# An inverse widened first on GpSimd, fp32r mask tiles, operands moved to multiples of 128 bytes, registers read only in the branch

## What was changed

Five things are changed. In a pair, POOL widens the inverse sums before it makes the low part of the next q, where it did so after that and the split of v. The two mask tiles become fp32r and are copied once from fp32 tiles at the start. Three unused tiles (`line_left`, `line`, `line_right`) shift the tiles behind them, so that the large operands begin at multiples of 128 bytes in a partition. `first_sel` shrinks to one column that is broadcast. ACT and DVE read the expert and the parity of a slot inside the branch that needs them, where they read both in every slot.

```diff
-        half_sel = sb("half_sel", [P, P], BF16)
-        mask_diag = sb("mask_diag", [P, MASK_BLOCK], BF16)
+        half_sel = sb("half_sel", [P, P], F32R)
+        mask_diag = sb("mask_diag", [P, MASK_BLOCK], F32R)
+        half_raw, mask_raw = prob["D"][:, 0:P], prob["D"][:, P:P + MASK_BLOCK]
...
+            pool.wait_ge(consts, 7)
+            g.tensor_copy(half_sel[:, :], half_raw).then_inc(consts, 1)
+            g.tensor_copy(mask_diag[:, :], mask_raw).then_inc(consts, 1)
...
             def pair(p, b, *weights):
+                if not is_first(p):
+                    widen(p - 1, 1 - b)
+                    pool.wait_ge(widened, p)
                 if has(p + 1):
                     if not is_first(p):
                         pool.wait_ge(v_split[1], p)
                     low_q(p + 1, 1 - b)
                     pool.wait_ge(q_split, p + 2)
                 split_v(0, p)
-                if not is_first(p):
-                    widen(p - 1, 1 - b)
                 split_weights(p, b, *weights)
                 split_v(1, p)
...
+LINE_LEFT = 32 - (128 + 6 * SLOTS + 7) // 8 * 8 % 32
...
-    return {"x_row": sb("x_row", [P, UNROLL, ROW], F32), "x_hi": sb("x_hi", [P, 2, D], F32R),
+    return {"x_row": sb("x_row", [P, UNROLL, ROW], F32),
+            "line": sb("line", [P, 16], F32), "x_hi": sb("x_hi", [P, 2, D], F32R),
...
                 split = read(act, 3, s, 1)
-                e = read(act, 0, s, E - 1)
-                par = read(act, 1, s, 1)
                 with act.If(split == 1):
+                    e, par = read(act, 0, s, E - 1, False), read(act, 1, s, 1, False)
...
                 split = read(dve, 3, s, 1)
-                e = read(dve, 0, s, E - 1)
-                par = read(dve, 1, s, 1)
                 with dve.If(split == 1):
+                    e, par = read(dve, 0, s, E - 1, False), read(dve, 1, s, 1, False)
...
         table = sb("table", [1, 6, SLOTS], I32)
+        sb("line_left", [P, LINE_LEFT], F32)
+        right("line_right", [P, 24], F32)
         const = {"ident": sb("ident", [P, P], F32)}
```

More of the change, by code:

```diff
@@ L207, in _ @@
             g.memset(ident[:, :], 0.0).then_inc(consts, 1)
-            g.memset(half_sel[:, :], 1.0).then_inc(consts, 1)
-            g.memset(mask_diag[:, :], 0.0).then_inc(consts, 1)
+            g.memset(half_raw, 1.0).then_inc(consts, 1)
+            g.memset(mask_raw, 0.0).then_inc(consts, 1)
             pool.wait_ge(consts, 3)
@@ L212, in _ @@
                             pattern=[[-1, P]], channel_multiplier=1).then_inc(consts, 1)
-            g.affine_select(out=half_sel[:, :], in_=half_sel[:, :], compare_op=ALU.is_ge, fill=0.0, base=0,
+            g.affine_select(out=half_raw, in_=half_raw, compare_op=ALU.is_ge, fill=0.0, base=0,
                             pattern=[[1, P]], channel_multiplier=-MASK_BLOCK).then_inc(consts, 1)
-            g.affine_select(out=mask_diag[:, :], in_=mask_diag[:, :], compare_op=ALU.is_gt, fill=MASKED,
+            g.affine_select(out=mask_raw, in_=mask_raw, compare_op=ALU.is_gt, fill=MASKED,
                             base=0, pattern=[[0, MASK_BLOCK]], channel_multiplier=1).then_inc(consts, 1)
             pool.wait_ge(consts, 6)
-            g.affine_select(out=half_sel[:, :], in_=half_sel[:, :], compare_op=ALU.is_ge, fill=0.0,
+            g.affine_select(out=half_raw, in_=half_raw, compare_op=ALU.is_ge, fill=0.0,
                             base=MASK_BLOCK - 1, pattern=[[-1, P]],
                             channel_multiplier=MASK_BLOCK).then_inc(consts, 1)
+            pool.wait_ge(consts, 7)
+            g.tensor_copy(half_sel[:, :], half_raw).then_inc(consts, 1)
+            g.tensor_copy(mask_diag[:, :], mask_raw).then_inc(consts, 1)
             def low_q(i, b):
@@ L570, in pair @@
                 turn("M1", p, b)
-            pe.wait_ge(consts, 7)
+            pe.wait_ge(consts, 9)
             score_unit("L0", 0, 0)
@@ L705, in each_expert @@
             return x.unsqueeze(1).broadcast_to([1, SLOTS, E])
-        first_sel = sb("first_sel", [P, P], BF16)
+        first_sel = sb("first_sel", [P, 1], BF16)
         first_mask = sb("first_mask", [P, E], F32)
@@ L902, in _ @@
             g.affine_select(out=first_sel[:, :], in_=first_sel[:, :], compare_op=ALU.is_ge, fill=0.0, base=0,
-                            pattern=[[0, P]], channel_multiplier=-1).then_inc(consts, 1)
+                            pattern=[[0, 1]], channel_multiplier=-1).then_inc(consts, 1)
             g.affine_select(out=skip_before[:, :, :], in_=skip_rank[:, :, :], compare_op=ALU.is_gt, fill=float(SLOTS),
@@ L1449, in rank @@
                 if type(i) is int and i == 0:
-                    done = t.matmul(g_ps[:, 3 * E:4 * E], first_sel[:, :], one_hot_b[:, :], start=True, stop=True)
+                    done = t.matmul(g_ps[:, 3 * E:4 * E], first_sel[:, :].broadcast_to([P, P]), one_hot_b[:, :], start=True, stop=True)
                 if type(i) is int and i == TILES - 2:
```

## What the kernel has to compute

```python
# attention, block = 64
scores = scale * q @ k.T;  scores = where(block_i >= block_j, scores, -1e9)
attn = softmax(scores);    x = (attn @ v)            # -> 2304 tokens x 512
# SoLU layer
h = x @ w_in;  solu = h * softmax(h);  x = layer_norm(solu) * g_ln @ w_out
# experts: e = argmax(x @ w_gate)
out[t] = gate_w[t] * sigmoid(x @ w_output_gate)[t, e] * (relu(x @ w1[e]) @ w2[e])
```

## Baseline

| what | value |
|---|---|
| median of 3 runs | 809.95 us (809.71 to 811.11) |
| the profiled execution | 809.57 us, its span 807.4 us |
| PE busy | 729.8 us (90% of the span), 4211 matmuls |
| DVE, ACT, POOL busy | 466.6, 388.8, 243.1 us |
| PE busy from 40 to 320 us (attention) | 259.02 of 280.00 us |
| PE busy from 340 to 560 us (SoLU, first slots) | 209.35 of 220.00 us |
| PE busy from 600 to 780 us (experts) | 173.47 of 180.00 us |

### Profiler output for the unedited kernel

One profiled execution on the slowest core, in us unless ns is written; L12 is line 12 of the kernel. 1 busy time (PEld: TensorE's weight loads), 2 busy tenths in 40 slices (PEclk: granted clock), 3 DMA queues, 4 the chain that ended last, 5 costly groups with the idle time before them and its releaser, 6 DMA issues.

```text
span 807.4 us, 15692 instructions
## 1 busy us (share of the span) xinstructions
PE 729.8 (90%) x4211; PEld 604.3 (75%) x4212; DVE 466.6 (58%) x1149; ACT 388.8 (48%) x830; POOL 243.1 (30%) x246
## 2 busy tenths in 40 slices
PE   3799999999987899999999999889999899989961
PEld 2688777878776788888888877668888788878850
DVE  3878778787863666666666765743511471515223
ACT  3778787887870233423232333253522562626245
POOL 0756657575644313333313111000100100000012
PEclk9999999999999999999999999999999999999985
DMA  6453645445303330101000001764711293516210
GB/s 159 118 148 93 156 102 141 123 119 144 88 18 124 102 118 27 65 26 65 26 13 26 13 27 54 252 250 153 262 53 40 77 322 128 206 69 224 71 42 3
DMA packets 36709, 85.75 MB, mean 106 GB/s; under 512 B 5232, under 2 KB 9328, under 8 KB 36656
## 3 DMA queue, kind: packets, MB, share of 16 engines
q1 hardware_dynamic: 32112, 73.81, 31.1%
q0 software_dynamic: 3680, 9.75, 3.2%
q10 hardware_dynamic: 864, 1.59, 0.5%
HBM read 69.04 MB, written 18.44 MB: 108 GB/s over the span
## 4 chain that ended last, share of the span: by engine, by line
PE 59%; DVE 3%; ACT 2%; issue 2%; ACTq 1%; POOL 0%; DVEq 0%; POOLq 0%
PE ffn_h_ps L1546 13%; PE ffn_h_ps L1514 13%; PE ffn_y_ps L1425 12%; PE ffn_h_ps L1405 11%; PE ffn_ct_ps L1529 2%; PE ffn_g_ps L1440 2%; PE ffn_ct_ps L1414 2%; PE ffn_h_ps L1569 1%; PE ffn_h_ps L1583 1%; PE ffn_h_ps L1484 1%; PE ffn_g_ps L1434 1%; ACT moe_ht_hi L1051 1%; ACTq L787 1%; ACT w_hi L1068 1%; DVE w_raw L1143 0%
## 5 line engine op out<-in xcount | busy, mean ns | idle before, releaser
L961 POOL DMA_INDIRECT out<-moe_y,moe_token x27 | 30.2, 1117 | 262.6 <-ACT moe_y L1057 261.8
L1220 DVE TENSOR_TENSOR moe_ht_lo<-ffn_ct_ps,moe_ht_hi 128x1024 fp32r<-128x1024 f32 x27 | 33.0, 1223 | 89.3 <-ACT moe_ht_hi L1051 89.3
L374 DVE TENSOR_REDUCE att_neg_max<-att_s_ps 128x1 f32<-128x512 f32 (+3 forms) x112 | 58.0, 541 | 42.2 <-PE att_s_ps L479 21.5
L293 ACT CAST att_pt_hi<-att_t_ps 128x512 fp32r<-128x512 f32 (+2 forms) x128 | 58.0, 479 | 46.9 <-PE att_t_ps L503 41.7
L381 DVE TENSOR_TENSOR att_pt_lo<-att_t_ps,att_pt_hi 128x512 fp32r<-128x512 f32 (+2 forms) x128 | 66.6, 541 | 1.8 <-ACT att_pt_hi L293 1.4
L226 POOL TENSOR_TENSOR att_q_st<-att_q_raw,att_q_st 64x1152 fp32r<-64x1152 f32 x15 | 40.0, 2668 | 84.4 <-DVE att_q_st L386 84.4
L1231 DVE TENSOR_TENSOR w_lo<-w_raw,w_hi 128x1024 f32 x48 | 55.6, 1219 | 16.7 <-ACT w_hi L1068 14.7
L1514 PE MATMUL ffn_h_ps<-w_hi,moe_x_hi 128*128 x152 | 61.5, 405 | 4.0 <-DVE w_lo L1231 2.1
L1546 PE MATMUL ffn_h_ps<-w_hi,moe_ht_hi 128*128 x152 | 62.1, 409 | 2.5 <-DVE moe_ht_lo L1220 2.2
L484 PE MATMUL att_s_ps<-att_k_hi,att_q_st 128*128 128x512 f32 (+3 forms) x128 | 50.8, 397 | 12.9 <-DVE att_k_lo L390 12.1
L925 POOL DMA_INDIRECT routed<-ffn_row,ffn_place_u x18 | 18.8, 1046 | 139.4 <-DVE ffn_place_u L1207 122.7
(11 more groups left out here) (258 smaller groups left out, 1978.8 us busy)
## 6 DMA issues: line engine op xcount, KB each, us to landing
w_raw<-in_w SPq DMA_DIRECT2D x64, 512.0 KB, 5.5
att_k_raw<-in_kT SPq DMA_DIRECT2D x32, 288.0 KB, 4.4
att_q_raw<-in_qT SPq DMA_DIRECT2D x32, 288.0 KB, 4.4
moe_x_row<-routed SPq DMA_DIRECT2D x25, 258.0 KB, 3.1
routed<-ffn_padding SPq DMA_DIRECT2D x20, 258.0 KB, 4.7
att_v_raw<-in_v SPq DMA_DIRECT2D x32, 160.0 KB, 2.8
att_w_raw<-in_w_in SPq DMA_DIRECT2D x8, 256.0 KB, 3.9
att_w_raw<-in_w_out SPq DMA_DIRECT2D x8, 256.0 KB, 3.8
```

What stands on the lines that cost most here:

```text
L293: done = nc.scalar.copy(dst(pt_hi), src)
L374: done = v.tensor_reduce(neg_max[:, b, c:c + 1], score[u][:, c0:c0 + min(P * (i + 1), SEQ)], AX_X, ALU.max, negate=True)
L961: g.indirect_dma_start(out, bass.IndirectOffsetOnAxis(ap=token[:, k:k + 1], axis=0), y[:, k % 2], None, bounds_check=TOKENS - 1, oob_is_er ...
L1220: v.tensor_tensor(ht_lo[:, :], ht_ps[:, :], ht_hi[:, :].bitcast(F32), ALU.subtract).then_inc(ht_lo_ready, 1)
```

## Forecast, written ahead of the run

PE was taken to bound the kernel in all three stages. From 810 us, 5.5 us for the widening, 1 us for the reads and 3 us for alignment were subtracted: about 800 us, between 772 and 811 us.

## Timing with the edit

Faster: a run takes 0.74% less time than it did.

Over ten runs of each, the changed kernel took 807.23 us (803.02 to 810.27) and the kernel before 811.25 us (809.71 to 816.6). The ratio is 0.9926 with a 95% interval of 0.9905 to 0.9947: 0.74% faster, 6.0 us, and between 4.3 and 7.7 us by the interval.

The account below looks back on a forecast made before the run.

Parts of the forecast that it names:

- The widening: Attention: POOL's widening put first fits its idle time; 0.37 us gained in each of 15 pairs, 5 to 6 us.
- The masks: Mask matmuls: 4-byte weight loads mostly hidden, put at nothing; up to 9 us lost if 0.07 us each is exposed.
- the bad case: PE's chain: mask weight load exposed, widening's gain turned into the wait for low parts, 817 us; slower given 0.15.
- The reads: ACT and DVE: register reads come off both engines, which matter only in the short tail; 1 us gained.
- The alignment: 512-column matmuls: if misaligned reading makes their excess, 25 to 35 us back, chance a third; 3 us counted as likelier.

## Afterwards

### Why the prediction was right, and which terms were off

The main cause of the 6.0 us is two waits that were taken away: PE's wait for POOL's widened inverse in attention, and register reads in the empty slots, the six at the end that hold no tokens. With the widening put first alone the kernel was 0.40% faster (3.2 us); with the reads moved into the branch alone, 0.30% (2.4 us); with the layout alone or the fp32r masks alone it did not change (ratios 0.9991 and 1.0007, both intervals holding 1). The forecast of 800 us, between 772 and 811, had the direction and the largest cause right, and the gain 4 us too large.

- **The widening: right, a little too large.** The step was that the copy fits into POOL's idle time and that PE's next release is DVE's low part, 0.37 us earlier in each of 15 pairs, 5 to 6 us. PE's wait for the two engines fell from 9.1 to 5.1 us, and a pair from 14.10 to 13.80 us on average: 0.30 us each, 4.4 us by the end of attention. The difference is in the hand-over. Before, PE began 0.05 us after POOL's copy ended (194.86 to 194.91 us); now it begins 0.15 us after DVE's low part (190.98 to 191.13 us). The gain is to be read from start to start of the waiting instruction, not between the ends of two releasers on different engines.
- **The masks: right in sum.** They were put at nothing, with a loss of up to 9 us if their 4-byte weight loads stood exposed by 0.07 us each. The loads went from 96 to 188 ns, and a pair with this alone stayed at 14.09 us. The assumption that they hide held but for two masks of the eight in a pair: behind a matmul of 128 columns they held the next matmul up 0.04 us longer, while four others held it up 0.01 us less than before (behind the last two PE waits anyway). The 817 us named for the bad case is not the sum of its terms: 810 - 1 + 9 is 818 us, or 815 us with the 3 us for alignment.
- **The reads: the right mechanism, under-sized.** The step was "1 us gained", since they matter only in the short tail. The tail gained 2.4 us: from the last large matmul to the end 21.04 us became 18.64 us. One read is about 0.53 us on ACT's sequencer (a load of 0.27 us, a second step of 0.15 us, and the steps between), two of three went away on each of two engines, and the slot is a ring through both, in which each engine waits for the other's output. The forecast gave no working for its 1 us. The trace of the kernel before held a sign of the size: ACT stood idle ahead of its scaling of a slot for 2.0 us in all, three times, marked "issue" (the engine waited for nothing that the profile shows). In the changed kernel this wait is gone.
- **The alignment: wrong.** The prediction counted 3 us and gave a third to 25 to 35 us, because 24 matmuls of 512 columns take 5.4 to 5.6 us where the columns alone at 2.4 GHz take 5.12 us. With all operands at multiples of 128 bytes they take 5.44 and 5.58 us as before. What makes the excess is open: that it is not alignment to 128 bytes is shown, nothing else.

That the time lies inside the range says little, as the range was 39 us wide and its lower part hung on the alignment. It was also partly luck that the sum came out near: the 3 us for the alignment, which brought nothing, and the excess of the widening were partly made up by the reads, which brought more than forecast.

### What to carry to other kernels

An operation on an engine that has idle time belongs in that idle time, right behind its input; what this is worth is the distance to the next releaser of whoever waits, not the whole of the wait that goes away. Register reads from a table cost about half a microsecond each here, on the sequencer, which a profile of busy times does not show; where the engines have no other work, as in empty slots, they set the pace, and then on all engines of the ring at once. A matmul that runs slower than its columns is no evidence for a cause: one run with the suspected cause alone settles it.

### What the runs showed of the hardware

The times of one kernel spread over 1% with nothing changed in it (807.9 to 816.6 us in 35 runs of the kernel before). The traces show one source: stretches of some 3 to 6 us in which TensorE is granted half its clock. Over the ten runs of the changed kernel the time rises, nearly in step, as the mean granted clock falls, from 803.02 us at 0.981 to 810.27 us at 0.968. One such stretch lies in the profiled execution of the kernel before, at the last token-holding slot. Its windows (us, busy times, then PEclk, DMA share, GB/s), and PE's timeline there:

```profile
775.30:778.00 2.70, 2.70 (x7) 2.10 (x7) 0.00 (x0) 0.00 (x0) 0.00 (x0) 0.50 0.44 104
```

```profile
774.03 0.49 PE L1546 MATMUL ffn_h_ps<-w_hi,moe_ht_hi 128*128 x1 [2.23 <-DVE moe_ht_lo L1220]
774.37 0.39 PE L1546 MATMUL ffn_h_ps<-w_lo,moe_ht_hi 128*128 x1
774.60 0.39 PE L1546 MATMUL ffn_h_ps<-w_hi,moe_ht_lo 128*128 x1
...
775.94 0.63 PE L1546 MATMUL ffn_h_ps<-w_hi,moe_ht_hi 128*128 x1
776.36 0.63 PE L1546 MATMUL ffn_h_ps<-w_lo,moe_ht_hi 128*128 x1
776.79 0.63 PE L1546 MATMUL ffn_h_ps<-w_hi,moe_ht_lo 128*128 x1
```

The granted clock is 0.50, which is the lower of its two levels (1.2 of 2.4 GHz), and the matmuls start 0.43 us apart instead of 0.23 us. PE had just waited 2.23 us. The changed kernel waited 2.32 us at the same place and kept its clock (24 matmuls in 5.85 us instead of 7.42), but lost it after another wait, 2.14 us at 639.74 us (7.38 instead of 5.84 us). So each profile held one such stretch among the experts, about 1.5 us, and the comparison of the two is fair. The profiled execution with the layout alone held four from 530 us on (4.36 us for 12 matmuls that otherwise take 2.8 us, and 7.39, 7.26 and 7.40 us for 24 that take 5.6 to 5.8 us) and took 815.43 us, though its undisturbed stretches are those of the kernel before. The profiled execution with the widening put first alone had one from about 23 to 29 us, after a wait of 3.0 us, and stood 1.5 us behind the changed kernel from there on. What decides whether a wait is followed by such a stretch, these runs do not show.

At the lower clock the spacing of 0.43 us is that of 512 columns at 1.2 GHz (0.427 us), with no excess; at the higher clock it is 0.227 us in the first matmuls of the SoLU layer (24 in 5.44 us), 0.233 us in the experts (24 in 5.58 us) and 0.236 us in the second matmuls of the SoLU layer (12 in 2.83 us), for 0.213 us of columns. In these rows whatever adds the 6 to 11% shows only at the higher clock.
